# The mean square of the attention output made one step later, behind the products of an even step

**Profiler page.** The page is one execution under the profiler, slowest core; times in us unless marked ns, Lnnn a source line. Parts: engine busy times, 40 slices in busy tenths (PEclk is TensorE's granted clock), DMA queues, the critical chain, the costliest instruction groups (busy, mean ns, idle before and its releaser), DMA issues.

```text
span 1016.9 us, 18062 instructions
## 1 busy us (share of the span) xinstructions
PE 992.6 (98%) x6084; PEld 911.7 (90%) x6084; DVE 757.7 (75%) x1533; ACT 543.4 (53%) x1161; POOL 575.5 (57%) x560
## 2 busy tenths in 40 slices
PE   5999999999999999999999999999999999999998
PEld 4777777779999999999999999999889988899887
DVE  6788988878788768787676767687757977478543
ACT  5677777765543555544544445554445544455432
POOL 6977988956885039780168840498006960079200
PEclk9999999999999999999999999999999999999999
DMA  8344444312122212122212221222214122131122
GB/s 274 93 141 135 139 140 142 95 34 83 63 67 80 63 63 82 64 73 65 71 63 71 77 73 52 75 72 75 71 42 145 64 82 66 65 125 57 52 63 93
DMA packets 48267, 87.75 MB, mean 86 GB/s; under 512 B 5074, under 2 KB 14290, under 8 KB 48178
## 3 DMA queue, kind: packets, MB, share of 16 engines
q1 hardware_dynamic: 48178, 86.60, 27.2%
HBM read 77.28 MB, written 4.87 MB: 81 GB/s over the span
## 4 chain that ended last, share of the span: by engine, by line
PE 91%; DVE 5%; issue 2%; ACT 2%; DMA 1%; SPq 0%; POOL 0%; DVEq 0%
PE BK L1100 26%; PE BK L1102 26%; PE BK L1101 26%; PE OP L1069 5%; PE TP L1053 5%; PE SC L1038 3%; DVE PR L785 2%; PE SC L1039 1%; ACT PR L540 1%; DVE X L818 1%; DMA Qraw<-in_qT 1%; DVE PT L807 0%; ACT PR L560 0%; PE BK L1156 0%; DVE NM L785 0%
## 5 line engine op out<-in xcount | busy, mean ns | idle before, releaser
L1100 PE MATMUL BK<-XC,WU 128*128 128x384 f32 x840 | 281.8, 335 | 0.1
L1102 PE MATMUL BK<-XC,WU 128*128 128x384 f32 x840 | 280.7, 334 | 0.0
L1101 PE MATMUL BK<-XC,WU 128*128 128x384 f32 x840 | 280.7, 334 | 0.0
L405 POOL TENSOR_TENSOR ST<-ST 128x256 f32<-128x256 f32 x60 | 61.7, 1028 | 298.3 <-DMA ST<-in_w_up 298.0
L884 DVE TENSOR_TENSOR WU<-ST,WU 128x512 fp32r<-128x512 f32 x177 | 178.4, 1013 | 0.0
L1100 PEld LDWEIGHTS BK<-XC,WU 128*128 128x128 f32 x840 | 157.7, 188 | 1.3 <-issue 0.6
L1101 PEld LDWEIGHTS BK<-XC,WU 128*128 128x128 f32 x840 | 157.7, 188 | 0.3
L1102 PEld LDWEIGHTS BK<-XC,WU 128*128 128x128 f32 x840 | 157.7, 188 | 0.0
L681 ACT ACTIVATE WD<-WR 128x512 fp32r<-128x512 f32 x84 | 53.0, 631 | 169.0 <-PE BK L1102 169.0
L932 DVE TENSOR_TENSOR WD<-WR,WD 128x512 fp32r<-128x512 f32 x84 | 63.0, 750 | 104.4 <-ACT WD L681 104.4
L625 ACT ACTIVATE WU<-ST 128x512 fp32r<-128x512 f32 x177 | 116.8, 695 | 1.0 <-POOL ST L408 1.0
(11 more groups left out here) (112 smaller groups left out, 1948.7 us busy)
## 6 DMA issues: line engine op xcount, KB each, us to landing
ST<-in_w_up SPq DMA_DIRECT2D x120, 256.0 KB, 2.8
WR<-in_w_down SPq DMA_DIRECT2D x84, 256.0 KB, 2.6
Kraw<-in_kT SPq DMA_DIRECT2D x15, 576.0 KB, 4.2
Qraw<-in_qT SPq DMA_DIRECT2D x15, 576.0 KB, 6.1
out_rows<-HF SPq DMA_DIRECT2D x18, 256.0 KB, 2.1
QO<-QA SPq DMA_DIRECT2D x15, 288.0 KB, 6.3
Vt<-in_v SPq DMA_DIRECT2D x16, 256.0 KB, 2.9
Kraw<-in_kT SPq DMA_DIRECT2D x2, 288.0 KB, 3.5
```

The lines of the kernel that those rows point to most:

```text
L405: pool.tensor_tensor(raw[:, 3], raw[:, 6], raw[:, 5], ALU.add).then_inc(s_done, 1)
L1100: pe.matmul(dst, w(0), x(0), start=start, stop=False, skip_group_check=skip_group_check)
L1101: pe.matmul(dst, w(0), x(1), start=False, stop=False, skip_group_check=skip_group_check)
L1102: return pe.matmul(dst, w(1), x(0), start=False, stop=stop, skip_group_check=skip_group_check)
```

**Timings so far.**

| | before |
|---|---|
| median of 3 runs | 1016.12 us |
| lowest, highest | 1015.96, 1018.23 us |
| the profiled execution's own time | 1018.68 us |
| its span | 1016.9 us |
| TensorE matmul busy | 992.6 us (98%) |
| VectorE busy | 757.7 us (75%) |
| ScalarE busy | 543.4 us (53%) |
| GpSimd busy | 575.5 us (57%) |
| mean granted TensorE clock | 0.999 |
| share of TensorE matmul in the chain that ended last | 91% |

**Reference program.**

```python
cum = np.cumsum(np.maximum(s, 0.0), axis=-1)
bias = -(cum[:, :, :, None] - cum[:, :, None, :])
scores = np.where(causal, -1e9, q @ k.T / 8 + np.minimum(bias, 0.0))
attn = softmax(scores)            # sum + 1e-9 in the divisor
x = (attn @ v)                    # as 2304 tokens x 512
rms = np.sqrt(np.mean(x * x, axis=-1, keepdims=True) + 1e-06)
xn = x / rms * rms_g
h = silu(xn @ w_gate) * (xn @ w_val) @ w_out       # 512 -> 1536 -> 512
g = h @ w_in; y = (g - np.tanh(g)) @ moe2_w_out    # 512 -> 2048 -> 512
```

**Patch.** The mean square's matrix product moves from step 9 to step 10 of its batch. VectorE reads it at the end of step 10 in place of the middle, behind the output of that step, and writes the output of step 9 at its usual place. TensorE's wait for the read stands one step later too, in front of the products of step 11, and its wait in front of the matrix product is, by the step number, for the output written in step 10.

```diff
-MS_AT, LOG_AT, EXP_AT, NEWTON_AT = STEPS + 9, STEPS + 11, STEPS + 11, (STEPS + 12, STEPS + 16)
+MS_AT, LOG_AT, EXP_AT, NEWTON_AT = STEPS + 10, STEPS + 11, STEPS + 11, (STEPS + 12, STEPS + 16)
...
             def batch(b, first=False, last=False):
                 for n in range(STEPS):
-                    early = root_events((MS_AT,), b, n)
                     for hh in range(2):
                         minima(b, n, hh)
                         if hh == 0 and (n >= 1 or not first):
                             recip(b, n - 1)
-                        if hh == 0 and early:
-                            output(b, n - O_LAG)
                         if n >= T_LAG or not first:
                             evacuate(b, n - T_LAG, hh)
-                        if hh == 0:
-                            for c, _ in root_events((MS_AT + 1,), b, n):
-                                read_mean(c)
-                    if (n >= O_LAG or not first) and not early:
+                    if n >= O_LAG or not first:
                         output(b, n - O_LAG)
+                    for c, _ in root_events((MS_AT,), b, n):
+                        read_mean(c)
                     for c, t in root_events(ADD_AT, b, n):
                         add_square(c, t)
```

**After the run.** About level: a run takes 0.14% more time than it did.

| | before | changed |
|---|---|---|
| median (22 runs each) | 1015.93 us | 1017.5 us |
| lowest, highest | 1014.96, 1018.23 us | 1015.75, 1020.07 us |
| ratio to before, 95% interval | | 1.0014 (1.0008 to 1.0020) |
| profiled execution, its own time | 1018.68 us | 1020.07 us |
| its span | 1016.9 us | 1018.3 us |

The changed kernel is slower by 0.14%, 1.4 us with an interval from 0.8 to 2.0 us. Its profile page shows engines as busy as before; the granted clock is full throughout and does not explain the difference.

A forecast was written before the change was run, and what follows sets the result against it. The prediction took TensorE, VectorE and ScalarE as all nearly full in the attention, with little slack. Two events at +0.25 us each, after half of 0.5 us given back, made 1016.6 us, 0.5 us above before; range 1015.4 to 1017.6 us.

The forecast's parts named there:

- wait about 0.8 us: TensorE after step 10's products: waits about 0.8 us for VectorE's output, then spends about 0.65 us on the mean square.
- about 0.5 us late per event: Start of step 11 on TensorE: 93.9 us against 93.4 us before, with VectorE reading 0.54 us before its minima.
- halving: Light steps behind each event: give back about half of the 0.5 us, leaving +0.25 us twice.
- its first sentence: Attention stage: TensorE, VectorE and ScalarE nearly full, with little slack, so a wait there does reach TensorE.
- 0.61 us per event: Five-block rows, 26.65 us with event, 26.04 us without: at most some 0.6 us per event to be had, 1.2 us in all.
- The other side that was named: End of step 10: outputs done when products end, both idles saved, 1015.2 us; no chance of its own given.

**Why the prediction was right in direction and kind and too small in size.**

A stretch is ten steps of the attention. Two stretches have an event in them, near 90 us and near 143 us, and the change acts there alone. An event is the mean square's product on TensorE and its read on VectorE.

**Main cause.** In its new place the product waits, by the step number in its wait, for the output that VectorE writes last in the same step. TensorE stands idle 0.80 us in front of the product, at both events, and all of it goes into the time. With that wait made one output shorter and nothing else changed, the stretch with the event fell from 27.20 to 26.39 us (27.19 to 26.34 us the second time), 0.83 us on average, and from 0.54 us above the kernel before to 0.29 us below it. The new place itself is thus worth 0.29 us per event, and the wait that came with it costs 0.83 us. The wait was not needed: the output it asks for reads another bank than the one that the mean square is written to.

**What was forecast and held.** That TensorE would be done with step 10's products near 92.4 us (92.46 us in the trace) and wait about 0.8 us (0.80 us) for an output ending near 93.2 us (93.16 us). That step 11 would be about 0.5 us late per event: counted without the 0.10 us that was there before the event, its first scores are through 0.42 us later than before and its products start 0.54 us later. A time above the kernel before, by less than 0.3%: 1.4 us of 1016 (interval 0.8 to 2.0 us). The range reached 1017.6 us, 1.5 us above the time before that it was built on, and the median is 1017.5 us. It held with little to spare, and since that distance lies inside the measured interval, in part by luck.

**The step that failed.** The forecast of 0.5 us in all came from halving: the light steps behind the event were to give back about half of each 0.5 us. They gave back nothing. From the products of step 12 to those of step 17 TensorE takes 12.87 us in the kernel before and in the changed one, and as much, to 0.01 us, with the wait shortened and with product and read left out. The windows show it, before and changed; the first columns are the stretch, its length and TensorE's busy time:

```profile
97.93:110.80 12.87, 12.40 (x116) 9.69 (x118) 12.05 (x48) 9.81 (x33) 10.10 (x12) 1.00 0.48 140
98.58:111.45 12.87, 12.39 (x117) 9.70 (x118) 12.03 (x48) 9.77 (x33) 9.23 (x11) 1.00 0.50 140
```

Making the product twice, with the wait shortened, kept TensorE 0.65 us longer and added 0.70 and 0.75 us to the stretch, where half would have been some 0.35 us; 0.09 us of that comes from a VectorE multiplication that ran longer behind it (0.90 us against 0.56 us). The reason, as far as the traces show it, is that TensorE sets the pace there: it is busy for 12.4 of these 12.87 us, and the same steps take the same time whether they begin late or not. The forecast had called the slack little in its first sentence and then counted on it. Without the halving its sum is 1.0 us, and with the 0.54 us measured it is 1.08 us; both lie inside the measured interval.

**A comparison that misled.** The forecast priced the old arrangement at 0.61 us per event, from a stretch with the event (26.65 us) and the next one without (26.04 us), and took most of its 0.86 us of idle time as hidden. The second stretch has a cost of its own of 0.3 us, by the trace a sum of squares that takes VectorE 0.94 us and holds the next minima. With product and read left out and the wait shortened the stretch takes 25.75 us. So the event costs 0.91 us in the kernel before: 0.62 us that product and read cost behind step 10's products with the shortened wait, and 0.29 us more for the old arrangement. These 0.29 us come from 0.86 us of idle time. Of the difference 0.21 us is a wait of step 10's transposes for ScalarE, which appears when that idle time is gone, as in the kernel with the shortened wait:

```profile
87.71 0.33 PE L1049 MATMUL TP<-ident,PR 128*128 128x128 f32 x1 [0.21 <-ACT PR L560]
```

The rest was not traced.

**The other side that was named.** That VectorE would be far enough ahead for the wait to vanish, at 1015.2 us, did not come about in the change. It describes the time well when the output is brought forward (0.9991 of the time before, 0.9982 to 1.0000) or the wait shortened (0.9996, 0.9987 to 1.0004); its 0.9 us below before lies inside both intervals.

**The read.** Its place at the end of step 10 costs 0.08 us per event (27.20 and 27.19 us against 27.10 and 27.12 us with the read in the middle of step 11), and 0.12 and 0.10 us with the wait shortened. It is a second, small part of the change's price.

**A better version.** Wait one output shorter, or output of step 10 early, and in both the read in the middle of step 11: stretches of 26.26 us, ratios to the kernel before of 0.9989 (0.9979 to 0.9999) and 0.9987 (0.9978 to 0.9997). The place behind step 10's products is thus better than the old one by 0.4 us per event, as soon as the product does not wait for that step's output. One rival was not run: the product left in step 9 with its read moved, which might save part of the 0.46 us that TensorE waited for it.

**What to carry to other kernels.**

When a piece of work moves by a step, work out again what each wait written as step number minus lag now asks for: here the formula stayed and its meaning went from an output that frees the bank to one in another bank. In these runs a wait of TensorE, the engine that sets the pace, went into the time whole (0.80 us of idle time, 0.83 us of time), unless it took the place of another wait of the same engine (1.23 us more in front of the product, 0.46 us less behind it, 0.88 us of time). So look for that other wait before taking a discount. A neighbouring stretch is a fair baseline only if its own side work is the same; leaving the work out of the kernel gave 25.75 us where the neighbour suggested 26.04 us.

**What the runs showed that was not expected.**

- A `tensor_scalar` of 128x384 took 0.54 to 0.56 us with its input in the accumulation bank and 1.60 us with its input in SBUF, both beside a GpSimd instruction of 1.40 to 1.41 us.
- The stretches reproduce to about 0.04 us in repeated profiles (26.27 and 26.24 us, then 26.24 and 26.28 us, for one kernel), while the time up to the first of them does not: the same products stand at 84.15 us in the profile of the kernel before and at 81.39 us in that of the kernel with the shortened wait, whose span (1013.5 us) is thus 3.4 us shorter for 0.6 us of real difference. A profile's span alone would have misled by more than the effect; the time between two like points did not.
- The profile called the 0.80 us in front of the product "issue", time in which it shows nothing that the engine waited for. Shortening the wait for the output took it away, so it was that wait.
